# Unit rows moved inside SBUF, a new order of the preparation, and adding DMAs for the lower parts of the gated products

**Profiler page.** How to read it: one execution, slowest core, us unless ns; L and a number is a source line. 1 busy time by engine, 2 the same in 40 slices (tenths; PEclk the granted TensorE clock), 3 DMA queues, 4 the chain that set the end, 5 groups by cost and what they waited for, 6 DMA issues and landing times.

```text
span 1173.4 us, 17259 instructions
## 1 busy us (share of the span) xinstructions
PE 1074.7 (92%) x5495; PEld 913.2 (78%) x5495; DVE 701.8 (60%) x2227; ACT 679.3 (58%) x1217; POOL 290.2 (25%) x260
## 2 busy tenths in 40 slices
PE   0456689999999999999999999989999999999997
PEld 0456678888888888888888878878888888888886
DVE  7798959999999999999999211212221313122211
ACT  5566646555555565665554333466666667676664
POOL 2211211111111111111111116733333333333332
PEclk9999999999999999999999999989999999999999
DMA  4988853433343443334332303320100101010000
GB/s 114 208 206 216 189 128 88 115 89 88 89 137 100 106 132 107 88 88 116 88 89 75 101 1 122 119 70 1 52 3 1 55 0 54 0 54 0 27 1 28
DMA packets 69051, 98.15 MB, mean 84 GB/s; under 512 B 5232, under 2 KB 58864, under 8 KB 68976
## 3 DMA queue, kind: packets, MB, share of 16 engines
q1 hardware_dynamic: 63792, 90.15, 27.0%
q0 software_dynamic: 5184, 7.08, 3.9%
HBM read 67.97 MB, written 29.24 MB: 83 GB/s over the span
## 4 chain that ended last, share of the span: by engine, by line
PE 34%; issue 26%; DVE 11%; DMA 11%; POOL 10%; ACT 6%; SPq 1%; POOLq 0%; DVEq 0%; ACTq 0%
PE gbank L1488 16%; POOL pl L556 10%; PE ybank L1488 10%; DMA rows_scratch<-pk 5%; DMA mm<-rows_scratch 4%; DVE prep L882 3%; PE sbank L1505 2%; DVE pk L882 2%; PE xbank L1517 2%; PE xbank L1516 1%; PE xbank L1520 1%; ACT L730 1%; PE xbank L1496 1%; DMA ytile<-in_w 1%; DVE state L1066 1%
## 5 line engine op out<-in xcount | busy, mean ns | idle before, releaser
L1488 PE MATMUL gbank<-xh,slab 128*128 128x512 f32 x1296 | 404.3, 393 | 1.5 <-ACT xh L641 1.5
L1488 PE MATMUL ybank<-ph,slab 128*128 128x512 f32 x1020 | 319.6, 395 | 4.8 <-ACT ytile L678 3.9
L1488 PEld LDWEIGHTS gbank<-xh,slab 128*128 128x128 f32 x1296 | 241.5, 189 | 50.2 <-ACT xh L641 1.7
L1488 PE MATMUL gbank<-xl,slab 128*128 128x512 f32 x648 | 253.3, 391 | 0.0
L1488 PEld LDWEIGHTS ybank<-ph,slab 128*128 128x128 f32 x1020 | 189.3, 189 | 42.9 <-issue 5.6
L531 POOL TENSOR_TENSOR pl<-hid,ph 128x512 fp32r<-128x512 f32 x72 | 99.7, 1384 | 461.4 <-ACT ph L671 461.4
L1488 PE MATMUL ybank<-pl,slab 128*128 128x512 f32 x510 | 199.6, 391 | 0.0
L556 POOL TENSOR_TENSOR pl<-hid,ph 128x512 fp32r<-128x512 f32 x96 | 125.6, 1309 | 268.0 <-ACT ph L817 268.0
L1368 DVE SCALAR_TENSOR_TENSOR hid<-gbank,hid 128x512 f32<-128x512 f32 x72 | 49.7, 691 | 214.4 <-ACT hid L808 214.4
L1488 PEld LDWEIGHTS gbank<-xl,slab 128*128 128x128 f32 x648 | 122.0, 188 | 26.2
L1488 PEld LDWEIGHTS ybank<-pl,slab 128*128 128x128 f32 x510 | 96.2, 189 | 20.8
(11 more groups left out here) (155 smaller groups left out, 1604.0 us busy)
## 6 DMA issues: line engine op xcount, KB each, us to landing
rows_scratch<-pk SPq DMA_DIRECT2D x24, 771.0 KB, 4.9
mm<-rows_scratch SPq DMA_DIRECT2D x96, 192.8 KB, 4.5
a_in<-in_a SPq DMA_DIRECT2D x24, 384.0 KB, 4.9
kq_in<-in_kq SPq DMA_DIRECT2D x24, 384.0 KB, 5.9
ytile<-in_w SPq DMA_DIRECT2D x36, 192.0 KB, 4.7
slab<-in_w POOLq DMA_DIRECT2D x36, 192.0 KB, 5.7
prep<-in_w SPq DMA_DIRECT2D x32, 192.0 KB, 2.5
y_scratch<-ytile SPq DMA_DIRECT2D x7, 768.0 KB, 5.4
```

Of the source, the lines that this page charges most:

```text
L1488: last = pe.matmul(out, slab[:, slot + part, cols], x, start=f, stop=l)
```

**Starting point.**

| | before |
|---|---|
| time, median of 3 (lowest to highest) | 1174.3 us (1172.87 to 1177.24) |
| the profiled execution, and its span | 1175.1 us, 1173.4 us |
| TensorE (PE) busy | 1074.7 us, 92% |
| TensorE weight loads (PEld) busy | 913.2 us, 78% |
| VectorE (DVE) busy | 701.8 us, 60% |
| ScalarE (ACT) busy | 679.3 us, 58% |
| GpSimd (POOL) busy | 290.2 us, 25% |
| pl by GpSimd in the gated block (L531) | 72 of 1384 ns |
| ph by ScalarE in the gated block (L671) | 72 of 637 ns |
| granted TensorE clock, mean | 0.997 |

**Reference program.**

```python
q, k, v, a_re, a_im: (4, 8, 768, 48)         # batch, heads, sequence, head_dim
mag = np.sqrt(a_re * a_re + a_im * a_im)
scale = np.minimum(mag, 0.999) / (mag + 1e-06)
a_re_n, a_im_n = (a_re * scale, a_im * scale)
for t in range(S):
    new_re = ar * S_re - ai * S_im           # ar, ai: a_re_n, a_im_n at t
    new_im = ar * S_im + ai * S_re
    kv = np.einsum('bhd,bhe->bhde', k[:, :, t], v[:, :, t])
    S_re, S_im = (new_re + kv, new_im)
    y[:, :, t] = np.einsum('bhd,bhde->bhe', q[:, :, t], S_re)

x = y as (3072 tokens, 384)
xn = x / np.sqrt(np.mean(x * x, axis=-1, keepdims=True) + 1e-06) * rms_g
g = xn @ w_gate                              # 384 -> 1536
silu = g * (1.0 / (1.0 + np.exp(-g)))
x = silu * (xn @ w_val) @ w_out              # 1536 -> 384

h = x @ w_in                                 # 384 -> 2048
g = np.maximum(h, 0.0) + np.log1p(np.exp(-np.abs(h)))
out = g @ w_out2                             # 2048 -> 384
```

**Patch.** The rows go from pk to mm in six DMAs per half of the heads, three for each of the real and imaginary parts, with no DRAM between; the channels are packed in another order so that a DMA moves three heads of 48 partitions, and the fourth head of a half goes as 32 and 16 partitions. mm is moved once unit m is prepared and the outputs of m - 1 are done; the next decay column of pk waits for the moves. ScalarE issues the weight loads of the first block itself, each behind the use of its staging buffer; only eight of the twelve blocks are awaited before the first tile, the rest before block 8. The lower part of a gated product is a negation by ScalarE and an adding DMA issued by GpSimd. In the first step the gated product stands later in VectorE's and ScalarE's order, and the first tile leaves out the two products of the zeroed ph and pl. In the lead and in the steps several operations of VectorE, ScalarE and TensorE change places.

```diff
 LEAD = 6
+EARLY = 8
 LAG = 1
...
 
-            def load_mm(m, hf, par):
-                after((pk_stored, 16 * (m + 1)), (ys_done[hf], m))
-                heads = slice(hf * HH, (hf + 1) * HH)
+            def move_rows(m, hf):
+                after((dprep.sem, dprep.at("Q", m)), (ys_done[hf], m))
                 for z in range(2):
-                    sp.dma_start(mm[z * D:(z + 1) * D, heads, :],
-                                 rows_d[par, z].rearrange("(h d) c -> d h c", d=D)[:, heads, :]).then_inc(
-                                     mm_loaded[hf], 16)
-
-            def store_pk(n, par):
-
-                after((dprep.sem, dprep.at("Q", n)))
-                sp.dma_start(rows_d[par].rearrange("z (j p) c -> p z j c", p=P), pk[:, :, :, :]).then_inc(pk_stored, 16)
-
-            def load_w1(f):
-                for kind in range(3):
-
-                    after((w_neg, 3 * f + kind + 1))
-                    sp.dma_start(stage1[:, kind, :], w1_d[f, kind]).then_inc(w_loaded[kind], 16)
+                    for p, n, d, j, h, heads in MOVES[hf]:
...
 
-            def lead(n, m, par, w1):
+            def lead(n, m, par):
+                if m is not None:
+                    move_rows(m, 0)
                 load_a(n + 1)
                 if m is not None:
+                    move_rows(m, 1)
+                load_kq(n)
+                if m is not None:
                     load_v(m)
-                    load_mm(m, 0, 1 - par)
-                    load_mm(m, 1, 1 - par)
-                load_w1(w1[0])
-                load_kq(n)
-                load_w1(w1[1])
-                store_pk(n, par)
 
             def step(n, m, par):
                 if m is not None:
                     load_v(m)
-                    load_mm(m, 0, 1 - par)
+                    move_rows(m, 0)
                 if n is not None and not (isinstance(n, int) and n + 1 >= NU):
                     load_a(n + 1)
                 if m is not None:
-                    load_mm(m, 1, 1 - par)
+                    move_rows(m, 1)
                 if n is not None:
                     load_kq(n)
-                if n is not None:
-                    store_pk(n, par)
 
             def store_y(T):
                 after((y_act, 2 * (T + 1)), (y_dve, T + 1))
...
                     pool.dma_start(slab[:, 6 * f + 2 * kind + 1, :], w1_d[f, kind],
-                                   accum_op=ALU.add).then_inc(w_lo, 16)
+                                   accum_op=ALU.add).then_inc(w_lo if f < EARLY else w_lo_late, 16)
 
             def w2_lo_of(slot):
                 q0 = sum(len(x) for x in W2_PLAN[:slot])
...
             def lo(T, f):
-                pool.wait_ge(hi_done, F1 * T + f + 3)
-                pool.tensor_tensor(pl[:, f % 2, :], hid[:, f % 2, :], ph[:, f % 2, :].bitcast(F32),
-                                   ALU.subtract).then_inc(lo_done, 1)
+                pool.wait_ge(neg_done, F1 * T + f + 1)
+                pool.dma_start(pl[:, f % 2, :], hid[:, f % 2, :], accum_op=ALU.add).then_inc(lo_done[f % 2], 16)
...
                 act.activation(x_columns(xh, par, col), sbank[:, 0:NJ * CH].rearrange("p (j t) -> p j t", j=NJ),
                                ACT.Copy).then_inc(xh_done, 1)
 
+            def load_w1(f, kind):
+                act.dma_start(stage1[:, kind, :], w1_d[f, kind]).then_inc(w_loaded[kind], 16)
+
             def w1_hi(f):
                 for kind in range(3):
...
+                        load_w1(f + 1, kind)
 
             def w2_hi_of(slot):
                 q0 = sum(len(x) for x in W2_PLAN[:slot])
...
                 act.wait_ge(gv_done, 2 * (F1 * T + f) + 1)
-                act.wait_ge(lo_done, F1 * T + f + 1)
+                need(act, lo_done[f % 2], 8 * F1 * T + 16 * (f // 2))
                 act.wait_ge(hi_done, F1 * T + f + 1)
                 act.activation(hid[:, f % 2, :], gbank[(2 * f) % 3][:, :], ACT.Silu).then_inc(silu_done, 1)
 
...
+
+            def neg(T, f):
+                act.wait_ge(hi_done, F1 * T + f + 3)
+                act.activation(pl[:, f % 2, :], ph[:, f % 2, :].bitcast(F32), ACT.Copy, scale=-1.0).then_inc(neg_done, 1)
 
...
@@ -698,16 +690,17 @@
                     x_sums(x)
                 w_rsqrt(n)
                 products_by_row(n)
+                if m is not None:
+                    lead_kt(m, 0)
                 front_sq(n + 1)
+                w1_hi(w1[0])
                 front_ln(n + 1)
                 front_r0(n + 1)
                 in_time(n + 1)
                 if x is not None:
                     lead_xh(x)
                 if m is not None:
-                    lead_kt(m, 0)
                     lead_kt(m, 1)
-                w1_hi(w1[0])
                 w1_hi(w1[1])
 
             def step(n, m, x, par=0, col=0, T=None, i=0, last=False):
...
                 if isinstance(n, int) and n == LEAD:
                     lead_y(x)
-                if T is not None:
+                if T is not None and T + i:
                     silu(T, 3 * i)
                 if n is not None:
                     mid_rest(n)
                 if T is not None:
+                    if not T + i:
+                        silu(T, 3 * i)
                     hi(T, 3 * i)
+                    neg(T, 3 * i)
                 if last and i:
...
+                if T is not None:
+                    neg(T, 3 * i + 1)
                 if T is not None and i == 0:
                     y_out(T)
                 if T is not None:
...
                     xh_of(x, par, col, T)
+                if T is not None:
+                    neg(T, 3 * i + 2)
                 if m is not None:
                     y_copy(m, 1)
...
             def decay_column(n):
-                need(dve, pk_stored, 16 * n)
+                need(dve, mm_loaded[0], MOVED * n)
+                need(dve, mm_loaded[1], MOVED * n)
                 tick(dve.tensor_copy(pk[:, :, :, 2 * CH], carry[:, :].unsqueeze(1).broadcast_to([P, 2, NJ])))
 
...
                     scale(n)
-                if T is not None:
+                if T is not None and T + i:
                     p_of(T, 3 * i)
                 if n is not None:
                     scaled_a(n)
...
                 if T is not None:
+                    if not T + i:
+                        p_of(T, 3 * i)
                     p_of(T, 3 * i + 1)
...
                     frame_sums(n)
                 if m is not None:
                     decay(m, 1)
+                    state_add(m, 0)
                 if n is not None:
                     scaled_frame(n)
                     decay_column(n)
                     last_products(n)
                     carry_of(n)
                     last(n)
-                if m is not None:
-                    state_add(m, 0)
-                if n is not None:
                     middle_products(n)
                     query(n)
                     middle(n)
...
                     limit_end(n)
                     fours_products(n)
                 if x is not None:
+                    lead_state(x, 1)
                     x_mean(x)
                 if n is not None:
                     fours(n)
...
                     total_products(n)
+                if m is not None:
+                    decay(m, 0)
                 if x is not None:
...
-                if n is not None and not (isinstance(n, int) and n + 1 >= NU):
-                    sum_of(n + 1)
-                if n is not None:
                     after_products(n, 2)
                     end_1(n)
                     after_sums(n, 2)
                     end_2(n)
                     after_products(n, 4)
-                if m is not None:
-                    decay(m, 0)
-                if n is not None:
                     end_3(n)
+                if n is not None and not (isinstance(n, int) and n + 1 >= NU):
+                    sum_of(n + 1)
+                if n is not None:
                     after_sums(n, 4)
                 if m is not None:
-                    decay(m, 1)
+                    lead_mask(m, 0)
                 if n is not None:
                     end_root(n)
                     after_products(n, 8)
                     after_sums(n, 8)
+                if m is not None:
+                    decay(m, 1)
+                if n is not None:
                     turn_of(n)
                     frame_products(n)
                     frame_sums(n)
...
                     last(n)
-                    middle_products(n)
                 if x is not None:
                     lead_low(x)
                 if n is not None:
+                    middle_products(n)
                     query(n)
                     middle(n)
                 if m is not None:
-                    lead_mask(m, 0)
+                    lead_mask(m, 1)
                 if n is not None:
                     odd_products(n)
                     odd(n)
-                if m is not None:
-                    lead_mask(m, 1)
```

(108 more changed lines are left out.)

**After the run.** New time over old: 0.9761, so faster.

The changed kernel takes 1146.95 us (median of 4 runs, 1144.83 to 1150.66) where the kernel before took 1175.77 us beside it (4 runs, 1172.87 to 1179.84): ratio 0.9761, 95% interval 0.9744 to 0.9779, faster by 28 us.

A forecast was written before the change was run, and what follows sets the result against it. It took TensorE and VectorE to run a close race in the steps and VectorE to bound the lead, where the gain lay; -9.4 - 2.5 made about -12 us, giving 1163 us, range 1153 to 1175 us.

The forecast's parts named there:

- the lead is VectorE's: Lead, 100 to 150 us: VectorE busy 45.62 of 50 us; new order and relieved DMA give 2 to 3 of 4.38 idle.
- unit 4's rows 5 us earlier: Lead: one direct move lands in 5 to 6 us, replacing transfers of 6.53 and 4.04; TensorE gets unit 4 some 5 earlier.
- The new order of the lead: Lead: reordered operations, together with the relieved DMA, give 2 to 3 us of VectorE's idle time; counted as 2.5 us.
- The gated product moved out of the preparation: First step: VectorE stands 9.4 us before its first gated product; moved behind the totals, nearly all goes; main term.
- The weights awaited before the first tile: Start of first tile: TensorE's 3.1 us wait for the last weight load goes with only eight of twelve blocks awaited.
- The zero products: First tile: skipping two blocks of zeros saves TensorE some work, counted as none because it waits for VectorE's mask instead.
- GpSimd's subtraction: Steps, 310 to 480 us: taking work off VectorE or GpSimd gives back at most the 1.75 us that TensorE stands.
- The strongest way to the other side: Steps: adding DMA of about 6 us delays SiLU, 1.3 us in 18 steps, 23 in all, 1185 us; slower 0.12.

**Why the prediction was wrong.**

The direction was right and the size was not: 12 us were forecast and 28 us came. The main cause of the measured gain is that the lead, the preparation of six units before the first tile, got shorter. Its rows no longer go through DRAM, and SyncE's list of DMA issues no longer delays them or the weights. The first tile starts 15.2 us earlier (156.5 to 141.3 us). Taking the rows through DRAM again in the lead alone loses 15 us of the 28.

Point by point:

- **The step that failed is the price of the lead: "the lead is VectorE's", with 2 to 3 us to be had from a new order and a relieved DMA.** It was read from a busy share of 91% (45.62 of 50 us), as if the idle 4.38 us of that window were all there is. The idle time comes back in every unit. Over four units VectorE was busy 85.62 of 95.71 us; after the change it is 84.58 of 87.13 us. So a unit went from 23.9 to 21.8 us with nearly the same work of VectorE, and only now is the lead VectorE's. The prediction also expected unit 4's rows 5 us earlier by the shorter path, once, and left even that out of its sum of 9.4 + 2.5. The first rows come 6.2 us earlier and four units follow: 6.2 + 4 x 2.15 = 14.8 us.
- **What filled the idle time was a loop that was looked at for less than one turn.** VectorE finishes the prepared rows (pk), they go to DRAM and back, VectorE needs them for the decay of the state, and what it does after that makes the next pk. The chain of waits of the kernel before from 20 to 126 us gives 42% to the two transfers; the prediction had looked at it from 125 us on. One turn of the loop (start us, us):

```profile
101.60 5.90 DMA rows_scratch<-pk
...
109.30 6.41 DMA mm<-rows_scratch
115.73 0.05 DVE state L1066
...
124.99 1.03 DVE pk L882 x2
```

  VectorE itself waited at least as long for ScalarE as for the rows. ScalarE stood for weight loads in that time, and where the chain passes it, a weight load (6.63 us from 48.24 us) and ScalarE's work on the weights stand right before the operation that VectorE waits for. Waits of the kernel before from 0 to 175 us (us in total, times, longest):

```profile
ACT slab L647 <- DMA ytile<-in_w: 24.9, 18, 3.0
...
DVE prep L910 <- ACT prep L593: 6.7, 4, 2.5
...
DVE state L1066 <- DMA mm<-rows_scratch: 4.6, 7, 1.0
```

  How the 8.6 us of the four units divide between the two is not shown. In the changed kernel, undoing the one (rows through DRAM in the lead) loses 15.1 us and undoing the other (weight loads on SyncE) 9.4 us.
- **What the moves need was not seen.** It was expected that a direct move is worth its shorter path, and the direct moves alone brought nothing (ratio 1.0006). Each move holds SyncE for 0.6 us, there are twelve a unit, and SyncE works its list in order: with the old list the moves wait behind a load of the next unit, and keys and queries wait behind moves and weight loads. With the list put in the new order and the weights issued by ScalarE they bring 10.5 us. The same list with the rows still through DRAM loses 14 us. With the weight loads back on SyncE, behind the moves, the changed kernel loses 9.4 us, because ScalarE waits for weights and VectorE for ScalarE; with one head a DMA in place of three (20 issues a unit) it loses 29 us, everything. So the channel order that lets three heads go in one DMA is not a detail of the change but a condition of its gain.
- **The new order of the lead, forecast with the relieved DMA at 2 to 3 us, was mis-sized:** with the old order in the changed kernel 4.5 us are lost.
- **The gated product moved out of the preparation, the main term at 9.4 us, was mis-sized.** It is worth 3.5 us, give or take 3. VectorE's wait of 9.4 us was real, but it is on the path only as far as TensorE then has to wait for VectorE; TensorE's wait for the mask of unit 5 grows by 1.6 us when the old place is restored, and no more.
- **The weights awaited before the first tile, a wait of 3.1 us that was to go, are worth nothing:** with all twelve blocks awaited again the tile starts at the same 141.3 us. The last of them was issued at 134.7 us and at 5.3 us to landing was there by some 141 us, since the lead ended sooner for ScalarE too.
- **The zero products were counted as nothing and are worth some 3 us** (2.6 to 3.3, close to the noise; they are 4.1 us of TensorE). The prediction argued that TensorE would wait for the mask instead; it waits 0.98 us.
- **GpSimd's subtraction was held harmless, and is not.** The prediction said that relief of VectorE in the steps gives back at most the 1.75 us in 170 that TensorE stands, which over some 480 us of steps would be 5 us, and then counted nothing. The subtraction stretches VectorE's operations beside it (a scan from 0.42 to 1.51 us, 46 us in all); undoing it costs 4.7 us and doing it alone brings 6.1 us. TensorE, busy 227.22 of the 230 us from 250 to 480 us before, is busy 230.00 after, and 228.94 with the subtraction put back. With the adding DMAs alone on the kernel before, TensorE's idle time from 200 to 650 us falls from 5.84 to 3.28 us, and what is left is mostly for rows from DRAM. Of the 6.1 us gained there the profiled executions show 3.2 us; the one of the kernel before was 2 us faster than the median it is measured against. The rest is open.
- **The strongest way to the other side did not happen.** The prediction let the adding DMA take 6 us and hold back a SiLU in each of 18 steps, 23 us in all. It lands in 3.7 us, and no SiLU is seen to wait for one.

The losses on undoing single parts of the changed kernel (rows through DRAM in the lead 15.1 us, GpSimd's subtraction 4.7, old order 4.5, gate 3.5, zero products 3.3) sum to 31 us of 28. They are not independent, each is good to about 3 us, and the weights on SyncE (9.4) and one head a DMA (29) overlap with the first. A share for each part of the change is therefore not to be had, only what each is worth with the others present.

**What to carry to other kernels.**

A busy share of 90% in a loop leaves idle time in every period, so count it once for each period and not once. Follow the chain of waits over two periods; if a transfer is in it every period, shortening it pays each time. Count DMA issues as time of the engine that issues them, in order; before a transfer is shortened, look at what its list makes it wait for and what waits behind it, and look at the engine that waits for the loads too: one that works in order passes its wait on to whoever needs its next result. Where VectorE is near its limit, look at what its operations take beside GpSimd's and what they take alone.

**What had not been expected of the hardware.**

- A DMA from SBUF to SBUF holds SyncE longer at its issue than one from DRAM: 0.59 us (median) for the moves between SBUF tiles (mm from pk), 0.41 us for the loads of mm from DRAM. With 12 instead of 4 of them a unit, issue time in the unit shown went from 2.1 us (2.07) to 7.7 us (3.69 + 4.00).
- The cost of splitting a transfer went with the issues, not with the bytes: 20 issues a unit took 12.5 us for the same bytes that 12 issues moved in 7.7 us.
- An adding DMA of 256 KB inside SBUF landed in 3.7 us and took 0.85 us of GpSimd, against 5.3 us for one of 192 KB from DRAM. With it and the negation in place of the subtraction on the kernel before, the mean of VectorE's scan fell from 692 to 418 ns and that of the state's decay from 579 to 352 ns. With the subtraction put back in the changed kernel the scan took 615 ns, but the decay only 347 ns; what an operation loses seems to depend on whether it meets the subtraction in time.
